# Exchanging the halves of the probabilities: two transfers between buffers, or two VectorE copies out of the bank

**Profile.** One profiled execution on the slowest core, in us unless ns is written; L12 is line 12 of the kernel. 1 busy time (PEld: TensorE's weight loads), 2 busy tenths in 40 slices (PEclk: granted clock), 3 DMA queues, 4 the chain that ended last, 5 costly groups with the idle time before them and its releaser, 6 DMA issues.

```text
span 1082.2 us, 25245 instructions
## 1 busy us (share of the span) xinstructions
PE 1054.1 (97%) x9355; PEld 947.6 (88%) x9355; DVE 891.6 (82%) x1461; ACT 935.3 (86%) x1748; POOL 832.1 (77%) x1222
## 2 busy tenths in 40 slices
PE   8898999999999999999999999999999999999998
PEld 7776989989889988889889989989989989889987
DVE  4788888888888888888888888888888888888876
ACT  3387898998998998998998898898898898898987
POOL 1765788788788888888888888888888888888850
PEclk9799999999999999999999999999999999999999
DMA  9800000000000000000000000000000000000000
GB/s 351 311 7 1 19 27 11 18 28 11 17 28 11 18 28 11 18 28 11 18 28 11 18 28 11 18 28 11 19 27 11 19 28 11 19 27 11 9 10 19
DMA packets 14873, 36.11 MB, mean 33 GB/s; under 512 B 1936, under 2 KB 10912, under 8 KB 14368
## 3 DMA queue, kind: packets, MB, share of 16 engines
q1 hardware_dynamic: 14752, 34.50, 9.0%
HBM read 23.40 MB, written 6.39 MB: 28 GB/s over the span
## 4 chain that ended last, share of the span: by engine, by line
PE 47%; ACT 18%; DVE 16%; issue 9%; DMA 7%; SPq 2%; POOL 0%; ACTq 0%; POOLq 0%; DVEq 0%
PE ps_h L664 11%; ACT sb_g_hi L1040 8%; DMA sb_probs_s<-sb_probs_t 7%; DVE ps_h L1300 6%; PE ps_h L659 6%; ACT sb_relu L1045 4%; PE ps_y L674 4%; PE ps_o L674 4%; PE ps_o L669 3%; PE ps_job L669 3%; DVE sb_g_lo L1285 3%; PE ps_job L674 3%; PE ps_y L669 3%; ACT sb_square L1032 2%; DVE sb_t_probs L1157 2%
## 5 line engine op out<-in xcount | busy, mean ns | idle before, releaser
L1430 POOL TENSOR_TENSOR sb_g_lo<-sb_square,sb_g_hi 128x500 fp32r<-128x500 f32 x376 | 478.8, 1273 | 31.4
L1300 DVE SCALAR_TENSOR_TENSOR ps_h<-sb_square,ps_h 128x500 f32<-128x500 f32 (+1 forms) x400 | 271.1, 678 | 49.7 <-ACT sb_square L1032 41.7
L1285 DVE SCALAR_TENSOR_TENSOR sb_g_lo<-ps_h,sb_g_hi 128x500 fp32r<-128x500 f32 (+1 forms) x400 | 269.8, 675 | 47.4 <-ACT sb_g_hi L1040 36.2
L1040 ACT ACTIVATE sb_g_hi<-ps_h 128x500 fp32r<-128x500 f32 (+1 forms) x400 | 233.5, 584 | 80.8 <-DVE ps_h L1300 79.3
L1290 DVE TENSOR_SCALAR sb_below<-ps_h 128x500 f32<-128x500 f32 (+1 forms) x376 | 253.3, 674 | 56.2 <-PE ps_h L659 53.0
L1052 ACT ACTIVATE sb_square<-sb_relu 128x500 f32<-128x500 f32 (+1 forms) x400 | 247.6, 619 | 6.7
L664 PE MATMUL ps_h<-sb_y_hi,sb_w_in_hi 64*128 64x500 f32 x748 | 245.0, 397 | 1.2 <-ACT sb_relu L1045 1.2
L664 PE MATMUL ps_h<-sb_y_hi,sb_w_in_lo 64*128 64x500 f32 x748 | 240.8, 388 | 0.0
L1032 ACT ACTIVATE sb_square<-sb_below 128x500 f32<-128x500 f32 (+1 forms) x376 | 234.4, 623 | 6.6
L664 PE MATMUL ps_h<-sb_y_lo,sb_w_in_hi 64*128 64x500 f32 x748 | 237.8, 384 | 0.0
L1045 ACT ACTIVATE sb_relu<-ps_h 128x500 f32<-128x500 f32 (+1 forms) x400 | 230.8, 577 | 4.1 <-PE ps_h L936 1.7
(11 more groups left out here) (195 smaller groups left out, 3244.7 us busy)
## 6 DMA issues: line engine op xcount, KB each, us to landing
sb_q_ring<-in_q SPq DMA_DIRECT2D x25, 250.0 KB, 3.2
sb_kv_ring<-in_v SPq DMA_DIRECT2D x12, 512.0 KB, 14.9
out<-sb_out_ring SPq DMA_DIRECT2D x24, 250.0 KB, 2.0
sb_kv_ring<-in_k SPq DMA_DIRECT2D x11, 512.0 KB, 10.0
sb_probs_s<-sb_probs_t SPq DMA_DIRECT2D x48, 95.7 KB
sb_w_stage<-in_moe_w_out SPq DMA_DIRECT2D x2, 1024.0 KB, 12.5
sb_w_stage<-in_moe_w_in SPq DMA_DIRECT2D x1, 1024.0 KB, 17.3
sb_w_in<-in_moe_w_in SPq DMA_DIRECT2D x1, 768.0 KB, 14.8
```

Source lines behind the costliest of these rows:

```text
L1040: nc.scalar.activation(g1_hi[:, place % SPLIT_RING, 0:width(n)], h1_bank(n, place), ACT.Relu).then_inc(g1_hi_ready, 1)
L1285: nc.vector.scalar_tensor_tensor(g1_lo[:, slot, 0:columns], h1_bank(n, place), 0.0, as_f32(g1_hi[:, slot, 0:columns]), ALU.max, ALU.subtra ...
L1300: nc.vector.scalar_tensor_tensor(h, square1[:, place % WORK_RING, 0:width(n)], 1.0, h, ALU.min, ALU.add).then_inc(g1_summed, 1)
L1430: nc.gpsimd.tensor_tensor(g2_lo[:, place % SPLIT_RING, 0:columns], square, as_f32(hi), ALU.subtract).then_inc(g2_split, 1)
```

**Timings so far.**

| | before |
|---|---|
| median of 3 runs | 1083.4 us (1083.35 to 1087.0) |
| profiled execution, its own time | 1084.27 us |
| its span | 1082.2 us |
| PE, PEld busy | 1054.1 us (97%), 947.6 us (88%) |
| DVE busy | 891.6 us (82%) |
| ACT busy | 935.3 us (86%) |
| POOL busy | 832.1 us (77%) |
| DMA `sb_probs_s<-sb_probs_t` | x48, 95.7 KB each |
| its share of the chain that ended last | 7% |
| L1300, L1285, L1290 on DVE, mean | 678, 675, 674 ns |
| L1040, L1045 on ACT, mean | 584, 577 ns |
| one chunk, 508.69 to 549.12 us | PE 39.89, PEld 35.58, DVE 34.19, ACT 36.53, POOL 33.31 us busy; clock 1.00 |

**Task.**

```python
def _attn_ref(q, k, v, agents):
    scale = 1.0 / np.sqrt(q.shape[-1])
    def sm(a, b):
        s = scale * (a @ b.transpose(0, 2, 1))
        s = s - s.max(-1, keepdims=True)
        e = np.exp(s)
        return e / (e.sum(-1, keepdims=True) + 1e-09)
    agent_v = sm(agents, k) @ v
    return sm(q, agents) @ agent_v
# x -> MLP 1:  h = x @ w_in;  g = h where h >= 1, 0 where h <= -1, else (h+1)^2/4;  x = g @ w_out
# x -> MLP 2:  r = max(x @ w_in, 0);  out = (s*r*r + b) @ w_out
```

**Patch.** Both transfers are replaced for chunks 2 to 24: VectorE copies rows 64 to 112 of the turned bank to rows 0 to 48 of `probs_s` at the end of its step 14, and rows 0 to 48 to rows 64 to 112 at the end of step 15. Chunk 1 keeps its transfers.

```diff
-            def swap_probs(c, slot):
-                sp.wait_ge(probs_t_ready, c + 1)
-                sp.dma_start(as_f32(probs_s[half_rows(0), slot]), as_f32(probs_t[half_rows(1), slot])).then_inc(probs_s_ready[slot], 16)
-                sp.dma_start(as_f32(probs_s[half_rows(1), slot]), as_f32(probs_t[half_rows(0), slot])).then_inc(probs_s_ready[slot], 16)
+            def swap_first():
+                sp.wait_ge(probs_t_ready, 2)
+                sp.dma_start(as_f32(probs_s[half_rows(0), 1]), as_f32(probs_t[half_rows(1), 1])).then_inc(probs_s_loaded, 16)
+                sp.dma_start(as_f32(probs_s[half_rows(1), 1]), as_f32(probs_t[half_rows(0), 1])).then_inc(probs_s_loaded, 16)
...
-                if jobs(i, phase):
-                    swap_probs(i + 1, (phase + 1) % CHUNKS_PER_TRIP)
...
             def await_swapped(n):
-                if n % TILES == 0 or n == LANES_FROM:
-                    pe.wait_ge(probs_s_ready[n // TILES % CHUNKS_PER_TRIP], (n // TILES + 2) // CHUNKS_PER_TRIP * 32)
+                if n == LANES_FROM:
+                    pe.wait_ge(probs_s_loaded, 32)
+                elif n % TILES == 0:
+                    pe.wait_ge(probs_s_ready, 2 * (n // TILES - 1))
...
+            def swap_probs(c, half):
+                slot = c % CHUNKS_PER_TRIP
+                if half == 0:
+                    dve.wait_ge(probs_turned, c + 1)
+                    if c >= IO_RING:
+                        dve.wait_ge(h1_ready, (c - IO_RING + 1) * TILES)
+                nc.vector.tensor_copy(probs_s[half_rows(half), slot], turn_bank(c)[half_rows(1 - half), 0:W]).then_inc(probs_s_ready, 1)
...
                         if j == softmax_at(i) + 3:
                             scale_q(i + 1)
+                        if j in (turn_at(i) + 2, turn_at(i) + 3):
+                            swap_probs(i + 1, j - turn_at(i) - 2)
```

More of the change, by code:

```diff
@@ L246, in build_program @@
         probs_t_ready = sem("probs_t_ready")
-        probs_s_ready = [sem(f"probs_s_ready{n}") for n in range(CHUNKS_PER_TRIP)]
+        probs_s_loaded = sem("probs_s_loaded")
+        probs_s_ready = sem("probs_s_ready")
         h1_ready = sem("h1_ready")
@@ L484, in iteration @@
                 if i == 1:
-                    swap_probs(1, 1)
+                    swap_first()
                 c, slot, there = chunk(i, phase, -2)
```

**Outcome.** Change in run time: +0.94%.

The kernel after takes 1093.84 us (median of 4 runs, 1092.27 to 1096.08) against 1083.38 us before: the ratio is 1.0094, 95% interval 1.0076 to 1.0111. That is 10.5 us slower, inside the stated range and 7.8 us above the predicted time, and the likeliest of the three cases was not the one that came.

A forecast was written before the change was run, and what follows sets the result against it. TensorE was taken to set the pace, busy 39.89 of 40.43 us per chunk. Its boundary wait changing by 0 to +0.3 us in 23 chunks adds 0 to 7 us to 1083.38 us: likeliest 1086 us, range 1077 to 1097 us.

The forecast's parts named there:

- the three cases: Whole kernel against before: faster by over 0.5%, chance 0.20; within 0.5%, 0.46; slower by over 0.5%, 0.34.
- The sum behind it: At the chunk boundary, TensorE's wait changes by 0 to +0.3 us per chunk, times 23 chunks: 0 to 7 us.
- way to a slower end: Addition behind the second copy starts 0.8 us later, ScalarE does not catch up, TensorE loses 0.6 us per chunk: 1098 us.
- Who waits for what: At the chunk boundary, TensorE's 0.95 us wait is not removed; its releaser changes from transfer to second copy.
- When the second copy ends: At the chunk boundary, VectorE's second copy ends between 518.25 and 518.55 us; the transfer landed at 518.25 us.
- What VectorE's work costs: In each chunk, 1.3 us more VectorE work, some 31 us in all, fits into its 6.2 us of idle time.
- What sets the pace: In the steady part, TensorE: busy 39.89 of 40.43 us per chunk, without a gap from 518.30 us on.
- The transfers: In the chunks changed, taking 190 KB of transfers away frees nothing that anyone waits for.

**Why the prediction was right in its range and wrong in its likeliest case.**

The change makes the kernel 10.5 us slower (1093.84 against 1083.38 us) mainly because exchanging rows on VectorE moves the start partition back and forth, and each such move keeps two instructions from overlapping: their starts are 0.71 us apart instead of 0.60 us. With the same two copies in the same places but without the exchange (rows 0 to 112 to rows 0 to 112, which leaves out what the copies are for) the kernel took 1085.67 us, 8.2 us less; 2.0 us over the kernel before remain.

The forecast was 1086 us, in a range of 1077 to 1097 us, with a chance of 0.46 for a time within 0.5% of the kernel before and 0.34 for the slower case that came. That the range held was in part luck. The sum behind it allowed 0 to 7 us, and the measured 10.5 us lie above that; it was the margin left for another way to a slower end that took them in.

**Who waits for what.** Said: the wait of TensorE at the chunk boundary is not removed, it changes its releaser from the transfer to the second copy, which ends about when the transfer landed. Right in kind. The copies end late enough that TensorE waits on: 23 waits for the second copy, 30.8 us of weight loads, against 22 waits and 20.9 us for the transfers.

**When the second copy ends: the step that failed.** Said: VectorE's second copy ends 0 to 0.3 us later per chunk than the transfer landed, 2.6 us in all at the likeliest, with starts 0.60 us apart as between other VectorE instructions, or 0.67 us at worst. The trace before had nothing that changes the start partition in that stretch, so nothing there showed more. Measured: counted from ScalarE's copy into `probs_t`, TensorE is released after 5.28 us instead of 4.88 us, 0.40 us later. Three spacings of 0.71 us lie on the way, 0.33 us in all over spacings of 0.60 us, and one more behind. It is the term of the sum that was mis-sized. With the rows not exchanged, where its spacing of 0.60 us does hold, TensorE is released after 4.91 us, 0.03 us later than before. The 2.0 us measured there are close to the 2.6 us forecast, but not for the reason given: the release hardly moved, and ScalarE's waits for additions grew (88.7 against 79.3 us).

**What VectorE's work costs.** Said: 1.3 us of work per chunk fits into the 6.2 us in which VectorE is idle. Wrong, and it was hidden in the sum. The idle time is not where the copies stand. They stand in front of additions for which ScalarE waits: 0.73 us more of waiting at each chunk boundary. With TensorE freed of any wait for the exchanged rows (it reads unexchanged rows in their place, so the results are other numbers), the kernel with the copies took 1088.28 us and the one without them 1071.06 us, 17.2 us apart, and TensorE's wait for ScalarE's relu was 42.0 against 22.2 us. In the kernel before TensorE loses 12 us at the boundary to the transfers, and the two costs overlap instead of adding: copies into a spare buffer, with the transfers kept, took 1088.68 us, 5.0 us more than before. So the 10.5 us can be cut in a second way: some 5.0 us are the copies' work and 5.2 us their later end as TensorE's releaser (1093.84 less 1088.68 us). The 8.2 us of the exchange run across both parts, since holding back the neighbours feeds both.

**What sets the pace.** Said: TensorE, busy without a gap from the boundary on. Half right. Two copies per chunk into a spare buffer, put into the kernel before where TensorE had no gap, in steps 3 and 4, cost 12 us (1095.79 us), and 0.40 us less work per chunk for ScalarE gave back 7.6 us in the kernel after the change (1086.20 us). So TensorE and the loop of ScalarE and VectorE (square, addition, rounding) run neck and neck, and a busy share of 97% on one does not make the others free. That is what fits all the runs; no run parts it into shares.

**The way to a slower end.** Said: the addition behind the second copy starts 0.8 us later, ScalarE does not catch up, 1098 us. The mechanism is there (ScalarE waits 0.29 us in front of the rounding behind this addition, where it waited for nothing, and 0.44 us more in front of the rounding before it), but by itself, with the wait for the transfers kept, it is worth 5.0 us and not 14 to 15 us. (0.6 us in each of 23 chunks are 13.8 us, which gives 1097 us; the 1098 us are 1 us too many.)

**The transfers.** Said: taking them away frees nothing. Right as the change has it; but the 12 us that they cost were to be had in another way. (TensorE could have read the exchanged rows at about 517.60 us, 0.23 us behind the matmul at 517.37 us, and not at 517.45 us; no term of the sum hangs on it.) TensorE waited for both transfers where it reads the rows of the first. The kernel before with one wait made into two, each where its rows are read, took 1071.02 us.

**What to carry to other kernels.**

Before an operation is moved to an engine with idle time, look at who waits for the instruction behind the place where it goes: 1.3 us of VectorE work per chunk cost 17.2 us over 23 chunks in front of additions that ScalarE waited for, and such copies on GpSimd, whose results are wanted four steps later, cost about 2 us (1073.34 against 1071.06 us), no more than the runs of one kernel differ. A place on GpSimd is no better by itself: with the same copies one of its steps later the kernel took 1126.97 us, because TensorE waited for them. For an instruction that starts on other partitions than its neighbours, count its full duration and that of the neighbour instead of the spacing of the starts. And before a wait is bought off with work, see whether it asks for more than its reader needs: one wait made into two gained 12 us and gave no engine more work.

**What the runs showed of the hardware that was not expected.**

- Two VectorE instructions of 0.68 us start 0.58 to 0.60 us apart; where the second changes the start among the partitions of what it reads or of what it writes, 0.69 to 0.71 us.
- A VectorE copy of 49x500 from buffer to buffer took 0.41 us where it started as GpSimd's instruction ended, and up to 0.96 us where it started inside one; three of those looked at (0.76, 0.60 and 0.67 us long) ended 0.27 to 0.28 us behind GpSimd's instruction. Its median was 0.47 us at the places of the change and 0.63 us with the copies moved forward, against 0.68 us out of a bank. 24 copies of 128 rows from buffer to buffer at the end of the kernel after, where GpSimd has nothing to do, took 0.41 to 0.42 us.
- GpSimd copied 49 rows of 500 with a shift of 64 partitions in 0.60 to 0.61 us, the same as 128 rows in place.
- Two transfers of 96 KB issued 0.78 us apart do not land together: with a wait of its own at the same place the first one was never waited for, while the wait for both had cost 12 us.
